# Batch 0's routing in another order, sums behind the scores, and twenty dummy transposes ahead of the experts

### Which function is being tuned?

```python
k_sum = k.reshape(B, H, nb, block, D).max(axis=3)
v_sum = v.reshape(B, H, nb, block, D).mean(axis=3)
scores_l = scale * (q @ k.T), kept where |i - j| < 16
scores_s = scale * (q @ k_sum.T) + log(block)
a = softmax(concat(scores_l, scores_s)); x = a @ concat(v, v_sum)   # B=2 H=8 S=768 D=64

expert_idx = argmax(normalised(x) @ normalised(emb).T / tau)        # 8 experts
for e in range(E):
    mask = expert_idx == e
    h = relu(x[mask] @ w1[e])                                       # 512 -> 1024
    out[mask] = gate_w[mask, None] * (h @ w2[e])
h = relu(out @ w_in)                                                # 512 -> 2048
result = (h * h) @ w_out
```

### What does the change do?

- In the first two head pairs the sums for the next pair stand behind the transposes of the probabilities, the scores and a fill of four transposes instead of in front of them, and ACT moves their result one step later.
- `ranks` of batch 0 runs earlier, into a free part of bank 4, and ACT copies its result out. The count of blocks and the place of each row are then computed by POOL (`place_first`), with comparisons against 0, 256 and 512 instead of a shift; DVE makes the tables (`lay_first`) and the hot vectors.
- The orders of PE, ACT and DVE in the last two pairs change: the fill, the scores and the last `add_sums` come earlier, `turn_pair(5)` stands behind the scores, `move_sums(3, 1)` comes before the exponentials.
- PE transposes the identity twenty times into bank 7 in front of its wait for the last exponentials and `turn_rows(0)`.

```diff
@@ -620,6 +623,34 @@
                 regroup_k(pair)
                 regroup_q(pair)
                 spread(pair - 2)
+
+            def add_experts(out_, a):
+
+                after(pool.tensor_tensor(a[:, :, 0:4], a[:, :, 0:4], a[:, :, 4:8], ALU.add))
+                after(pool.tensor_tensor(a[:, :, 0:2], a[:, :, 0:2], a[:, :, 2:4], ALU.add))
+                return pool.tensor_tensor(out_, a[:, :, 0], a[:, :, 1], ALU.add)
+
+            def place_first():
+
+                of = rb[:, 0, :, :]
+                pool.wait_ge(ranks_read, 1)
+                for full in range(EARLY):
+                    last = pool.tensor_scalar(over[:, full, :], rank0[:, TILES * E:], float(full * TB), None, ALU.is_gt)
+                after(last)
+                after(pool.tensor_tensor(of[:, 0, :], over[:, 0, :], over[:, 1, :], ALU.add))
+                after(pool.tensor_tensor(of[:, 0, :], of[:, 0, :], over[:, 2, :], ALU.add))
+                after(pool.tensor_tensor(be[:, :, :], tri_e[:, :, :],
+                                         of[:, 0, :].unsqueeze(1).broadcast_to([P, E, E]), ALU.mult))
+                after(add_experts(of[:, 1, :], be[:, :, :]))
+                after(pool.tensor_scalar(of[:, 2, :], of[:, 1, :], float(TB), None, ALU.mult))
+                pool.sem_inc(blocks_counted, 1)
+                after(pool.tensor_tensor(rt[:, 4, :, :], rank0[:, 0:TILES * E].rearrange("p (t e) -> p t e", e=E),
+                                         of[:, 2, :].unsqueeze(1).broadcast_to([P, TILES, E]), ALU.add))
+                after(pool.tensor_tensor(rt[:, 5, :, :], rt[:, 4, :, :], rt[:, 3, :, :], ALU.mult))
+                add_experts(rs[:, 4, :], rt[:, 5, :, :]).then_inc(rows_placed, 1)
+
+            place_first()
+            pool.wait_ge(rows_placed, 1)
             spread(PAIRS - 2)
             spread(PAIRS - 1)
 
...
@@ -823,11 +854,15 @@
 
                 pair = 2 * it + par
                 nxt = (it, 1) if par == 0 else (it + 1, 0)
-                sums(*nxt)
+                if pair > 1:
+                    sums(*nxt)
                 turn_probs(it, par, 0)
                 scores(*nxt, 0)
                 if fills:
                     fill(it + 1, par, 0)
+                if pair < 2:
+                    pe.wait_ge(prob_moved[0], 2 * pair + 1)
+                    sums(*nxt)
                 values(it, par, 0)
                 if pair > 0:
                     pe.wait_ge(parts_moved, pair + 2)
...
@@ -894,11 +929,11 @@
                 pe.wait_ge(hot_made, b + 1)
                 pe.matmul(ps_tot(bank, at), hot, ones[:, :], start=True, stop=True).then_inc(totals_made, 1)
 
-            def ranks(b, bank):
+            def ranks(b, bank, at=0):
                 pe.wait_ge(totals_moved, b + 1)
-                pe.matmul(ps_cnt(bank), tot_t[:, :], id_e[:, :], start=True, stop=True)
-                pe.matmul(ps_rank(bank), tri[:, :], hot, start=True, stop=False)
-                pe.matmul(ps_rank(bank), tot_t[:, :], before[:, :, :].rearrange("p t e -> p (t e)"), start=False,
+                pe.matmul(ps_cnt(bank, at), tot_t[:, :], id_e[:, :], start=True, stop=True)
+                pe.matmul(ps_rank(bank, at), tri[:, :], hot, start=True, stop=False)
+                pe.matmul(ps_rank(bank, at), tot_t[:, :], before[:, :, :].rearrange("p t e -> p (t e)"), start=False,
                           stop=True).then_inc(ranked, 1)
 
             def slots(b, bank):
...
@@ -914,9 +949,9 @@
 
             scores(3, 0, 0)
             turn_logits(0, 5)
+            sums(3, 0)
             fill(3, 1, 0)
             pe.wait_ge(logits_read, 1)
-            sums(3, 0)
             turn_probs(2, 1, 0)
             fill(3, 1, 1)
             pe.wait_ge(consts_made, 2)
...
@@ -927,26 +962,27 @@
             pe.wait_ge(totals_moved, 1)
             pe.wait_ge(parts_moved, 7)
             turn_pair(4)
+            fill(3, 1, 2)
             wait_turned(5)
+            pe.wait_ge(before_made, 1)
+            ranks(0, 4, at=GT * P)
             add_sums(3, 0)
+            scores(3, 0, 1)
+            pe.wait_ge(ranks_read, 1)
             turn_probs(2, 1, 1)
-            scores(3, 0, 1)
-            fill(3, 1, 2)
             values(2, 1, 1)
 
-            pe.wait_ge(before_made, 1)
-            pe.wait_ge(qk_moved_act, 2 * PAIRS)
-            ranks(0, 7)
             scores(3, 1, 0)
             sums(3, 1)
             turn_probs(3, 0, 0)
             values(3, 0, 0)
-            pe.wait_ge(parts_moved, 8)
+            add_sums(3, 1)
+            scores(3, 1, 1)
+            pe.wait_ge(means_moved, 8)
             turn_pair(5)
-            scores(3, 1, 1)
             wait_turned(6)
-            add_sums(3, 1)
             turn_probs(3, 0, 1)
+            pe.wait_ge(qk_moved_act, 2 * PAIRS)
             slots(0, 7)
             values(3, 0, 1)
 
...
@@ -1041,6 +1077,8 @@
                 if (t, f) == (0, 6):
                     pe.wait_ge(slots_read, 2)
 
+            pe.wait_ge(slots_read, 1)
+            keep_warm(psum[:, 7, :], 20)
             pe.wait_ge(exped, 2 * PAIRS)
             turn_rows(0, bank=0)
             values(3, 1, 1)
...
@@ -1211,8 +1249,11 @@
                 pair = 2 * it + par
                 nxt = (it, 1) if par == 0 else (it + 1, 0)
                 move_prob(it, par, 0)
-                move_parts(*nxt)
+                if pair > 1:
+                    move_parts(*nxt)
                 exps(it, par, 1, first=first)
+                if pair < 2:
+                    move_parts(*nxt)
                 if fills:
                     move_k(it + 1, par)
                 if pair > 0:
...
@@ -1268,19 +1309,21 @@
             move_parts(3, 0)
             exps(3, 0, 0)
             move_pair(4)
+            act.wait_ge(ranked, 1)
+            act.copy(rank0[:, :], psum[:, 4, GT * P:GT * P + TILES * E + E]).then_inc(ranks_read, 1)
+            move_q(3, 1)
             move_prob(2, 1, 1)
-            move_q(3, 1)
 
             exps(3, 0, 1)
             move_prob(3, 0, 0)
             move_prob(3, 0, 0, hh=1)
             move_parts(3, 1)
+            move_sums(3, 1)
             exps(3, 1, 0)
             move_pair(5)
             move_pair(5, half=1)
             move_prob(3, 0, 1)
             move_prob(3, 0, 1, hh=1)
-            move_sums(3, 1)
 
             exps(3, 1, 1)
             move_prob(3, 1, 0)
...
@@ -1607,10 +1650,11 @@
                 dve.wait_ge(totals_made, b + 1)
                 dve.tensor_copy(tot_t[:, :], ps_tot(bank, at)).then_inc(totals_moved, 1)
 
-            def lay_blocks(b, bank):
-
-                of = rb[:, b, :, :]
-                dve.wait_ge(ranked, b + 1)
+            def lay_blocks(bank):
+
+                of = rb[:, 1, :, :]
+                dve.wait_ge(blocks_made, 1)
+                dve.wait_ge(ranked, 2)
                 link(dve.tensor_scalar(rbi[:, 0, :], ps_cnt(bank), float(TB - 1), None, ALU.add))
                 link(dve.tensor_scalar(rbi[:, 1, :], rbi[:, 0, :], TB.bit_length() - 1, None,
                                        ALU.logical_shift_right))
...
@@ -1618,28 +1662,19 @@
                 link(dve.tensor_tensor(be[:, :, :], tri_e[:, :, :], of[:, 0, :].unsqueeze(1).broadcast_to([P, E, E]),
                                        ALU.mult))
                 link(dve.tensor_reduce(of[:, 1, :], be[:, :, :], AX.X, ALU.add))
-                if b == 1:
-                    link(dve.tensor_scalar(of[:, 4, :], of[:, 1, :], rb[:, 0, 3, E - 1:E], None, ALU.add))
-                begin = of[:, 4 if b == 1 else 1, :]
-                dve.tensor_scalar(of[:, 2, :], begin, float(TB), None, ALU.mult)
-                link(dve.tensor_tensor(of[:, 3, :], begin, of[:, 0, :], ALU.add))
+                link(dve.tensor_scalar(of[:, 4, :], of[:, 1, :], rb[:, 0, 3, E - 1:E], None, ALU.add))
+                dve.tensor_scalar(of[:, 2, :], of[:, 4, :], float(TB), None, ALU.mult)
+                link(dve.tensor_tensor(of[:, 3, :], of[:, 4, :], of[:, 0, :], ALU.add))
 
 
                 link(dve.tensor_tensor(cmp_b[:, :, :], of[0:1, 3, :].unsqueeze(1).broadcast_to([1, MAXB, E]),
                                        blocks_i[:, :].unsqueeze(2).broadcast_to([1, MAXB, E]), ALU.is_le))
-                link(dve.tensor_reduce(cnt_b[:, b, :], cmp_b[:, :, :], AX.X, ALU.add))
-                if b == 0:
-                    link(dve.scalar_tensor_tensor(out=cnt_b[:, 2, :], in0=cmp_b[:, :, E - 1], scalar=-float(E),
-                                                  in1=cnt_b[:, 0, :], op0=ALU.mult, op1=ALU.add))
-                    dve.tensor_copy(blk_tab0[:, 0:EARLY], cnt_b[:, 2, 0:EARLY])
-                    dve.tensor_scalar(blk_tab0[:, EARLY:EARLY + 1], of[0:1, 3, E - 1:E], 32.0, None, ALU.mult)\
-                       .then_inc(blocks_made, 1)
-                else:
-                    link(dve.tensor_tensor(cnt_b[:, 3, :], cnt_b[:, 2, :], cnt_b[:, 1, :], ALU.add))
-                    dve.tensor_scalar(blk_tab[:, 0:MAXB], cnt_b[:, 3, :], float(E - 1), None, ALU.min)
```

(50 more changed lines are left out.)

### What does the profiler show before the change?

How to read it: one execution, slowest core, us unless ns; L and a number is a source line. 1 busy time by engine, 2 the same in 40 slices (tenths; PEclk the granted TensorE clock), 3 DMA queues, 4 the chain that set the end, 5 groups by cost and what they waited for, 6 DMA issues and landing times.

```text
span 539.6 us, 10031 instructions
## 1 busy us (share of the span) xinstructions
PE 521.6 (97%) x4085; PEld 446.7 (83%) x4085; DVE 267.8 (50%) x438; ACT 232.8 (43%) x416; POOL 88.9 (16%) x128
## 2 busy tenths in 40 slices
PE   7799988899999999999999999999999999999997
PEld 7588867788998989999888888888888888888885
DVE  6477868768575866647762222243222234222222
ACT  6477756565676664545552222133222233222221
POOL 7352312212553022351010000000000000000000
PEclk9899999899999999999999999999999999999999
DMA  9987605796769858687410000030000012000002
GB/s 224 218 187 145 163 2 167 249 382 207 285 215 369 291 160 295 206 298 271 158 39 1 0 1 0 30 127 1 0 2 1 1 39 79 0 1 0 1 0 78
DMA packets 55626, 66.00 MB, mean 122 GB/s; under 512 B 20504, under 2 KB 38936, under 8 KB 55584
## 3 DMA queue, kind: packets, MB, share of 16 engines
q1 hardware_dynamic: 52192, 53.87, 32.7%
q0 software_dynamic: 3392, 11.54, 6.1%
HBM read 55.43 MB, written 9.96 MB: 121 GB/s over the span
## 4 chain that ended last, share of the span: by engine, by line
PE 92%; DMA 2%; SPq 2%; issue 1%; DVE 1%; ACT 1%; POOL 0%; POOLq 0%
PE psum L973 26%; PE psum L975 26%; PE psum L974 25%; PE psum L785 2%; PE psum L804 2%; PE psum L724 2%; PE psum L746 1%; PE psum L967 1%; DMA v_win<-in_v 1%; PE psum L766 1%; PE psum L814 1%; PE psum L1077 1%; SPq L391 1%; DMA x_rows_sb<-x_rows,gather_tab 1%; PE psum L880 1%
## 5 line engine op out<-in xcount | busy, mean ns | idle before, releaser
L1828 DVE TENSOR_TENSOR h_sq<-h_relu 128x512 f32<-128x512 f32 x48 | 33.2, 692 | 140.2 <-ACT h_relu L1388 140.2
L1388 ACT ACTIVATE h_relu<-psum 128x512 f32<-128x512 f32 x48 | 28.7, 598 | 145.8 <-PE psum L975 145.8
L973 PE MATMUL psum<-wb_hi,h_hi 128*128 128x512 f32 x208 | 82.5, 397 | 0.1
L975 PE MATMUL psum<-wb_hi,h_lo 128*128 128x512 f32 x208 | 81.1, 390 | 0.0
L974 PE MATMUL psum<-wb_lo,h_hi 128*128 128x512 f32 x208 | 81.0, 389 | 0.0
L973 PE MATMUL psum<-x_hi,win_hi 128*128 128x512 f32 x192 | 74.9, 390 | 0.0
L975 PE MATMUL psum<-x_hi,win_lo 128*128 128x512 f32 x192 | 74.7, 389 | 0.0
L974 PE MATMUL psum<-x_lo,win_hi 128*128 128x512 f32 x192 | 74.7, 389 | 0.0
L973 PE MATMUL psum<-x_hi,wa_hi 128*128 128x256 f32 x224 | 63.9, 285 | 0.0
L975 PE MATMUL psum<-x_hi,wa_lo 128*128 128x256 f32 x224 | 63.4, 283 | 0.0
L974 PE MATMUL psum<-x_lo,wa_hi 128*128 128x256 f32 x224 | 63.4, 283 | 0.0
(11 more groups left out here) (223 smaller groups left out, 875.0 us busy)
## 6 DMA issues: line engine op xcount, KB each, us to landing
w_raw<-in_moe_w SPq DMA_DIRECT2D x56, 512.0 KB, 6.1
win_raw<-in_moe_w_in POOLq DMA_DIRECT2D x8, 512.0 KB, 7.1
w_raw<-in_moe_w_out SPq DMA_DIRECT2D x8, 512.0 KB, 4.3
k_raw<-in_k SPq DMA_DIRECT2D x8, 384.0 KB, 5.0
q_raw<-in_q SPq DMA_DIRECT2D x8, 384.0 KB, 6.4
v_win<-in_v SPq DMA_DIRECT2D x8, 384.0 KB, 6.1
x_rows<-x_all SPq DMA_DIRECT2D x2, 1536.0 KB, 9.5
x_rows_sb<-y_rows SPq DMA_DIRECT2D x6, 512.0 KB, 3.9
```

The lines of the kernel that those rows point to most:

```text
L973: pe.matmul(o, l_hi, r_hi, start=start, stop=False)
L975: return pe.matmul(o, l_lo, r_hi, start=False, stop=stop)
L1388: act.activation(h_relu[f % 2][:, :], ps_h2[:, f % 2, :], ACT.Relu).then_inc(relu_made, 1)
L1828: dve.tensor_tensor(h_sq[f % 2][:, :], h_relu[f % 2][:, :], h_relu[f % 2][:, :], ALU.mult)\
```

### What were the times without the change?

| | |
|---|---|
| median of three runs | 543.83 us (540.64 to 545.06) |
| the profiled execution | 541.54 us, its span 539.6 us |
| busy share: PE, PE weight load, DVE, ACT, POOL | 97%, 83%, 50%, 43%, 16% |
| chain that ended last | PE 92%, DMA 2%, SP's queue 2%, others 1% or less |

### What happened to the run time?

Change in run time: -0.6%.

| | before | changed |
|---|---|---|
| median, us | 542.67 (540.64 to 545.06, 6 runs) | 538.57 (538.41 to 539.86, 6 runs) |
| profiled execution, its span | 541.54, 539.6 | 538.41, 536.5 |
| PE busy, POOL busy in the span | 521.6, 88.9 us | 519.6, 92.4 us |
| mean granted clock of the profiled execution | 0.994 | 1.000 |

The ratio on record is 0.994, interval 0.9916 to 0.9965: faster by 0.35 to 0.84%. The 543.83 that stands ahead of the prediction was the median of three runs; with six it is 542.67.

The account below looks back on a forecast made before the run. PE was taken to bound the kernel, busy 97% of the span with 92% of the chain of waits. Start 3.3 plus hand-over 2.2 gave 5.5 us, 543.8 to 538.3 us, range 535.5 to 541.8.

Parts of the forecast that it names:

- The start, forecast at 3.3 us: First pairs: transposes, scores and a fill run inside PE's 3.08 us wait for the second value window; 3.3 us lasting gain.
- every later pair is PE-bound, so it carries to the end: Attention after the start: later pairs are bound by PE, so the start's 3.3 us lasts to the end.
- The hand-over, forecast at 2.2 us: Attention to experts: clock gains of 0.9 and 0.65 us, about 0.7 from ranks, less up to 0.3 overshoot: 2.2 us.
- The clock: forecast 0.9 and 0.65 us: Hand-over: at full clock, eight expert transposes save 0.9 us and the values 0.65 us.
- The dummies: forecast 2.2 to 2.6 us for twenty: Before the expert transposes: twenty dummies at 0.11 to 0.13 us fill 2.2 to 2.6 us; transposes start about as before.
- Their overshoot beyond the landing of the rows: Hand-over: an overshoot costing up to 0.3 us, subtracted from the gain.
- Rows sooner by 1.5 us: Hand-over: ranks move ahead and POOL's spread of the means comes earlier, so gathered rows land 1.5 us sooner than 97.66.
- the matmuls for the list of tokens would barely move: Hand-over: the slots matmuls barely move, since PE now waits for two ACT copies before them.
- The 0.7 us from ranks leaving PE's tail: End of attention: moving ranks out of PE's tail gains about 0.7 us.
- PE's end of attention stays where it is: End of attention on PE: its time of 95.5 us stays unchanged.
- The way to slower: POOL's chain of about fifteen small operations delays the spread, tables and dummies hold back experts: 545 us; slower, chance 0.02.

### Why was the prediction right in its time and too large in its gain?

**What the change brought.** The kernel went from 542.67 to 538.57 us, a ratio of 0.994 (0.9916 to 0.9965), and from 541.38 to 537.86 in a second comparison. The main cause, by the medians, is the start. With the sums behind the transposes and scores, PE works while the second value window is still loading: the idle 3.1 us and the slow clock behind it (0.64 between 19.45 and 24 us) are gone. The move alone, in the kernel before, took 541.54 to 539.23 us (the ratio's interval is 0.994 to 0.9996); putting it back into the changed kernel gave 540.16, which is 1.6 to 2.3 us above the changed kernel's two medians (taken in other comparisons, so a coarse figure). The rest is the hand-over to the experts, where earlier routing and dummies together save 1.6 us in the traces; by the medians it is 1.4, from 541.54 to the 540.16 with the sums put back, which is not clear of noise. Which of the two is larger in a given execution stays open: in the two traces of the changed kernel the start kept only 0.6 and 1.7 us, counted from the first scores.

**The forecast of 538.3 us** met 538.57, partly by luck, because two errors cancelled: the starting figure of 543.83 was 1.2 us high for this kernel (542.67 over six runs, 541.54 and 541.38 later), and the forecast gain of 5.5 us was larger than the 3.5 to 4.1 us of the medians. The sum of 5.5 was itself at its upper end: the hand-over's terms, 0.9, 0.65 and 0.7 less up to 0.3, give 1.95 to 2.25, of which 2.2 was taken.

**The start, forecast at 3.3 us.** The mechanism was as described: sums at full clock, the first values at 20.65 instead of 24.16 (0.9 of it arose before the first scores). The failed step is "every later pair is PE-bound, so it carries to the end". The move alone kept 2.93 us as far as the logits in its trace, but the changed kernel kept 0.6 and 1.7 in its two traces (from the first scores to the logits 55.63 us before; 55.02 and 53.96). What took the difference is PE's own instruction stream: the stops described below add up to 2.3 and 1.3 us of idle time in these two traces, which with the 0.6 and 1.7 gives 2.9 and 2.95. The remaining 0.4 of the 3.3 was a matter of size: with the sums moved alone the first values came 3.13 us sooner after the first scores, and PE then waited 0.60 us instead of 0.41 for ACT's key copy. PE stopped, with 0.7 to 1.65 us between the starts of two matmuls and all data present, behind matmul 220, 344, 468 or 592, which lie 124 apart; with forty do-nothing instructions put ahead (539.34 us) the stops, 0.44 and 1.54 us, stood behind 324 and 448, exactly the twenty matmuls earlier that forty instructions make up. So the stops belong to the blocks of 256 instructions and not to the work. They came in the first 40 us, where the DMA engines are loaded (share 1.22 between 19.45 and 24 us in the changed kernel's first trace; 0.96 with the sums moved alone, where PE did not stop). PE went on 1.3 to 1.7 us after the end of a 16 KB instruction packet. No stop of that kind was in the trace of the kernel before: PE, held up by its wait for values, reached the first three of these places 2.7 to 5.1 us after their packets' ends. The Trainium skill, "Runtime: NRT & Kernel Launch", section on instruction fetch mechanics, says that the instruction memory is refilled in 16 KiB blocks of 256 instructions by the sequencer's own DMA queue. The traces agree in the size, 31 packets for 0.51 MB, and in the spacing; the same section calls the cost of a block boundary mostly hidden, and here it was up to 1.65 us. That DMA load is what makes the blocks late fits where the stops stand, but was not tested on its own, and no run shows it.

**The launch.** 0.9 of the 3.1 us between the two first traces lies before the first scores, in code that the change does not touch. The clock there rose to 2.4 GHz at 4.9 us in the changed kernel's trace and at 9.1 us in the other, and the same changed kernel started its first scores at 10.23 us in one trace and at 11.09 in another. Whoever compares two single traces of this kernel must look at that part by itself. The parts are not independent, though: counted from the launch, the two traces of the changed kernel came to the logits at 65.25 and 65.05 us, since the one that started sooner stopped longer.

**The hand-over, forecast at 2.2 us**, measured 1.6. Its terms:

- The clock: forecast 0.9 and 0.65 us. Measured 0.89 (eight transposes from 1.93 to 1.04) and 0.65 (values from 1.57 to 0.92). Right, but 0.28 of it did not reach the first expert matmul, which now waits 0.20 us for a DVE result: from the first of the transposes to it took 3.36 us before and 2.10 changed, 1.26 less.
- The dummies: forecast 2.2 to 2.6 us for twenty, measured 2.18. Their overshoot beyond the landing of the rows was put at up to 0.3 us, although rows 1.5 us sooner and dummies that end about where the rows had landed before would have made it more. It is about 0.65: without the dummies the rows arrived at 96.10, 2.38 us after the last transposes of the probabilities began; in the changed kernel these began at 92.85, so the rows would be there at about 95.23 (an estimate from these rows), and the dummies ended at 95.88.
- Rows sooner by 1.5 us: counted from the logits, 0.9 (96.10 less 66.14 without dummies, 97.66 less 66.76 before). That the matmuls for the list of tokens would barely move was right: they started 21.68 us after the logits before and 21.92 changed, held by ACT's copies (0.92 us). The 0.9 us is what DVE saves behind them: its writing of the table for the gathers took 1.22 us beside POOL's spread at 89.60 in the kernel before, and 0.17 changed.
- The collision of DVE and POOL did not vanish, it moved: DVE's writing of the hot vectors now took 1.45 us where the same shape had taken 0.41, and the table of blocks 1.21 us for three numbers, both while POOL copied the spread (84.14 to 85.63, and 81.09 to 82.44). It cost the rows little: the hot vectors were done at 86.75, before PE began the list's matmuls at 87.17, and DVE's copy of their result began 0.2 us after they ended. It may have cost PE's tail up to 0.32 us, which ACT waited for DVE's last row maximum (an estimate from the trace; no run took the collision away). The Trainium skill, "SBUF — State Buffer", section "Terms", calls the port pair that VectorE and GpSimd share an exclusive lock, held for the whole instruction. The durations agree: the stretched operations end at 82.46 and 85.89, just after the copies' 82.44 and 85.63.
- The 0.7 us from ranks leaving PE's tail: measured 0.25 (from the logits to the last transposes of the probabilities, 27.85 before and 27.60 changed). The forecast had also said that PE's end of attention stays where it is, which does not go with this gain. New waits took the rest, among them 0.92 us for ACT's copies of the transposed pair. Of the hand-over's terms this one was the most mis-sized.
- 0.25 us was lost behind the hand-over and not forecast: from the first expert matmul to the end, 438.44 us without dummies and 438.69 with them. PE arrives sooner, and waits for a DVE copy that stands behind the splits of the weights:

```profile
104.70 1.94 PE L915 MATMUL psum<-x_t,emb_t 128*32 128x128 f32 x48 [0.27 <-DVE x_t L1540]
```

**What each part is worth**, by single traces: moved sums 2.9 us less what the stops take, routing alone 1.0, dummies 1.1 alone but 0.6 once routing is earlier, since both shorten the same wait. By time the dummies can't be seen in the changed kernel: 538.41 us without, 538.57 and 537.86 with them.

**The way to slower**, that POOL's chain of small operations would come too late, did not come about: the chain ran from 76.29 to 81.02, and the values that need the spread waited for it 0.48 us, a wait that later ones may in part have absorbed.

### What carries over to other kernels?

When work is moved into a wait, ask what sets the pace after it: here the gain on the data path was cut by the engine's instruction stream, which a timeline shows only as idle time without a releaser, on a grid of instruction numbers and not the same from one execution to the next (a gap of the same length at the same place each time is something else). Take a wait away at its source before padding it: once the rows came earlier, the dummies lost half their worth, and a train of dummies that outlasts the wait costs its overshoot. An operation that takes three times its usual time is not yet a cause: look whether what follows it would have been ready. For effects of 1 us in 540, cut the traces into parts at fixed instructions and compare part by part, with the launch as a part of its own, and look where the traced execution lies among the others.

### What did the runs show of the hardware?

- PE stopped for 0.4 to 1.65 us (between two starts) at places 124 matmuls apart, in the first 40 us, differently from one execution to the next; it went on 1.3 to 1.7 us after a 16 KB instruction packet had ended, and in eight traces never sooner.
- An operation of VectorE on three numbers took 1.21 us, and one of 240 elements a lane 1.45 instead of 0.41, while GpSimd copied 24x1408 elements.
- After 1.67 us of idle time, with shorter waits ahead of it, PE's next eight transposes ran at 1.2 GHz (1.94 us). Twenty transposes in that place kept the clock at 1.00.
- The time at which the clock first rose to 2.4 GHz differed by 4.2 us (4.9 and 9.1) between two executions with the same first instructions, and the first scores by 0.9 us.
